# A recurrent attention kernel: the norm chain's small operations behind the last two joins, one attend behind the last growth

### What does this kernel compute?

```python
def _attn_ref(q, k, v, beta):          # 4 x 8 heads, 768 tokens, 48 wide
    k_n = k / (np.linalg.norm(k, axis=-1, keepdims=True) + 1e-06)
    for t in range(S):
        y[:, :, t] = q_t @ state
        v_old = k_t @ state
        state = state + beta_t * outer(k_t, v_t - v_old)
```

### What does the change do?

On VectorE the three parts of the norm chain leave their places at the end of levels 4, 5 and 6. The first goes behind the join and the right side of level 5, the second behind the join of level 6, the third behind the low part of level 6. On TensorE the attend of the second lane goes from ahead of the last growth to behind it.

```diff
                     if prepare and lv == NL - 2:
                         right_side(q, 0)
                         right_side(q, 1)
+                    if parts and lv == NL - 2:
+                        parts[0]()
+                    if parts and lv == NL - 1:
+                        parts[1]()
                     if prepare and lv == NL - 1:
                         low_part(q, 0)
                         low_part(q, 1)
-                    if parts and lv > L0 + 1:
-                        parts[lv - L0 - 2]()
+                    if parts and lv == NL - 1:
+                        parts[2]()
...
                     elif advance and lv == NL - 1:
                         attend(i, 0)
-                        attend(i, 1)
 
                 for lv in range(L0 + 1, NL):
...
                     if prepare:
                         grow(q, lv, 0)
                         grow(q, lv, 1)
+                if advance:
+                    attend(i, 1)
```

### What does the profiler show before the change?

The page is one execution under the profiler, slowest core; times in us unless marked ns, Lnnn a source line. Parts: engine busy times, 40 slices in busy tenths (PEclk is TensorE's granted clock), DMA queues, the critical chain, the costliest instruction groups (busy, mean ns, idle before and its releaser), DMA issues. The chain is left out here.

```text
span 908.4 us, 18889 instructions
## 1 busy us (share of the span) xinstructions
PE 813.1 (90%) x7618; PEld 705.5 (78%) x7618; DVE 564.2 (62%) x1018; ACT 389.4 (43%) x794; POOL 284.2 (31%) x418
## 2 busy tenths in 40 slices
PE   1389899998999999589999999999579999999998
PEld 1388788887888888578888888888557888888886
DVE  7968887788887867574263363363496636474442
ACT  5546755567555675352231241140144324243321
POOL 5956678666786551040020020020260000000000
PEclk9989999999999999899999999999879999999999
DMA  4513443234331353140000000000000000000000
GB/s 115 146 40 66 96 101 83 62 66 97 100 71 39 68 149 119 45 165 1 1 0 0 0 0 0 0 1 1 1 0 1 35 8 27 36 1 35 1 35 35
DMA packets 24446, 41.99 MB, mean 46 GB/s; under 512 B 9904, under 2 KB 14640, under 8 KB 23216
## 3 DMA queue, kind: packets, MB, share of 16 engines
q1 hardware_dynamic: 24368, 40.90, 16.7%
HBM read 34.30 MB, written 4.72 MB: 43 GB/s over the span
## 5 line engine op out<-in xcount | busy, mean ns | idle before, releaser
L659 ACT ACTIVATE joined<-bank 128x512 f16<-128x512 f32 x96 | 53.8, 593 | 112.8 <-PE bank L772 112.8
L1167 POOL TENSOR_TENSOR rstd<-vareps,neg_half 128x1 f32<-128x1 f32 x24 | 23.7, 986 | 193.7 <-DVE vareps L1189 193.7
L1430 ACT ACTIVATE kr<-bank 128x512 f32<-128x512 f32 x48 | 28.4, 594 | 96.6 <-PE bank L927 96.6
L1520 DVE TENSOR_TENSOR sq<-kr 128x512 f32<-128x512 f32 x48 | 35.4, 739 | 52.4 <-ACT kr L1430 52.1
L925 PE MATMUL bank<-w_in_hi,x_tile_hi 128*128 128x512 f32 x144 | 57.4, 399 | 9.8 <-DVE x_tile_lo L1177 9.8
L664 ACT ACTIVATE inv_t<-bank 128x512 f16<-128x512 f32 x120 | 65.3, 606 | 0.4 <-PE bank L776 0.4
L484 DVE TENSOR_TENSOR joined<-bank,level_mask 128x512 f16<-128x512 f32 x96 | 62.7, 685 | 4.1 <-PE bank L760 2.9
L354 POOL TENSOR_TENSOR ib<-neg_b,id 128x512 f16<-128x512 f32 x46 | 58.2, 1293 | 18.3 <-DVE neg_b L475 15.7
L749 PE MATMUL bank<-kq 48*128 48x128 f32 x384 | 31.7, 311 | 33.2 <-DMA kq<-in_kq 19.5
L760 PE MATMUL bank<-joined,ib 128*128 128x64 f16 x960 | 47.4, 195 | 14.4 <-POOL ib L354 8.8
L1150 ACT ACTIVATE gT_hi<-bank 128x512 fp32r<-128x512 f32 x24 | 13.9, 597 | 108.0 <-PE bank L1063 108.0
(11 more groups left out here) (176 smaller groups left out, 2236.2 us busy)
## 6 DMA issues: line engine op xcount, KB each, us to landing
kq<-in_kq SPq DMA_DIRECT2D x24, 384.0 KB, 6.0
k_row<-in_k_row SPq DMA_DIRECT2D x12, 512.0 KB, 4.2
raw<-in_k_block SPq DMA_DIRECT2D x12, 384.0 KB, 3.9
v_row<-in_v_row SPq DMA_DIRECT2D x12, 384.0 KB, 3.5
out_dram<-o_sb SPq DMA_DIRECT2D x6, 768.0 KB, 3.3
raw<-in_w_sg SPq DMA_DIRECT2D x1, 2304.0 KB, 8.8
raw<-in_w_in SPq DMA_DIRECT2D x3, 512.0 KB, 5.8
raw<-in_w_k SPq DMA_DIRECT2D x1, 1536.0 KB, 6.5
```

What stands on the lines that cost most here:

```text
L659: nc.scalar.activation(blocks(inv[q % 2][:, lane], lv, 0), packed(bank_a[lane], lv), ACT.Copy).then_inc(inv_ready[lane], 1)
L1430: nc.scalar.activation(kr[:, f % 2, :], banks.of("k", n.KF * t + f)[:, 0:TC], ACT.Relu).then_inc(k_read, 1)
L1520: nc.vector.tensor_tensor(sq[:, f % 2, :], kr[:, f % 2, :], kr[:, f % 2, :], ALU.mult).then_inc(sq_ok, 1)
```

### How long did it take before?

| | |
|---|---|
| median of 3 runs | 909.74 us (909.35 to 910.35) |
| profiled execution, its own time | 910.22 us |
| its span in the trace | 908.4 us |
| TensorE matmul busy | 813.1 us (90%) |
| VectorE busy | 564.2 us (62%) |
| ScalarE busy | 389.4 us (43%) |
| GpSimd busy | 284.2 us (31%) |

### What happened to the run time?

The edit saved 1.0% of the run time.

The changed kernel takes 901.92 us, the median of five runs (898.28 to 902.25), against 909.74 us before. The ratio is 0.9898, with a 95% interval of 0.9875 to 0.9922: faster by 7.8 us. The profiled execution took 901.92 us, its span 900.1 us against 908.4 us. A second measurement, on another chip, gave 900.79 against 909.08 us, ratio 0.9902 (0.9886 to 0.9919).

The account below looks back on a forecast made before the run. Steps set by TensorE's order bound the kernel until about 370 us, the next gram waiting for ScalarE's last copy in nine. 909.7 less 3.9 us of join waits and a little for earlier ones gave 905.6 us, range 902.5 to 909.5.

Parts of the forecast that it names:

- the later attend buys nothing: TensorE, end of step: holding the second attend back gains nothing, since the gram waits for ScalarE's gapless copies.
- the last join has room for the four operations: VectorE, level 6: 1.38 us now ahead of the last join costs little; one attend covers most, ScalarE's copy comes last.
- The way to a slower kernel: Last join so late that the last growth releases the gram: 0.4 us in ten steps, 913.5 us; slower 0.07.
- The price of the four operations: VectorE ahead of the level-5 join: the norm chain's first four operations take 1.38 us, from 187.74 to 189.12.
- The sum, 909.7 less 3.9 and a little: Whole kernel: 909.7 less 3.9 us of level-5 growth waits, a little for waits ahead of 100 us: 905.6 us.
- The path: ScalarE's level-5 copies wait for the level-5 growth, so its stretch and the next gram move forward by each wait removed.

### Why was the prediction wrong in size?

The prediction was 905.6 us, faster by 4.1; the kernel took 901.9, faster by 7.8, just below the range of 902.5 to 909.5 us. The direction and the place were right, the size was not.

**Main cause of the gain.** VectorE worked off the first four small operations of the norm chain (the norms of the keys of a later tile) ahead of the level-5 join, its masking of one level of the inverse, at a time when GpSimd ran its three products of neighbouring keys, and each of the first three could last until the product beside it ended. In the step with the longest wait they took 1.29, 0.94 and 0.52 us, where each takes 0.17 or 0.18 without the products. The join came late, and TensorE's level-5 growth, which multiplies what the join writes, waited up to 1.51 us. Two runs show it. With only those four operations moved behind the join the kernel took 902.2 us; with them left in the old place and only GpSimd's products left out it took 901.8 us (908.9 before in both comparisons).

**That the later attend buys nothing (right for the steps, open for the clock).** It was argued that the gram, TensorE's first work in the next step, waits for ScalarE's last copy, so that earlier work on TensorE is of no use. With the norm chain moved alone the steps at full clock take 27.41 us, as in the full change, though TensorE then idles 1.21 us ahead of the gram and not 1.07. The attend moved alone gave 907.1 against 908.9 us. In its profile the steps with equal waits are no shorter (28.10 against 28.09 us); what is shorter are two steps that had a stretch of half clock before and have none here. Whether the attend's place prevents such stretches was not shown.

**That the last join has room for the four operations (right).** Moved alone they stand ahead of the last join together with the second part of the chain, 1.62 us in all, and the steps still take 27.41 us. In the full change the second part ends with 0.72 us to spare in VectorE's wait for the high half of the right side. The way to a slower kernel, a last growth that waits for the last join, did not come about. (Its price, 0.4 us in ten steps on top of 909.7, is 913.7 us and not 913.5.)

**The price of the four operations (wrong as a reason).** They were taken at 1.38 us, from one step. From the first of them to the join it is 0.91 us with the products left out, and up to 3.13 us beside them. The prediction saw only their place ahead of the join; in that place without the products they make no matmul wait.

**The sum, 909.7 less 3.9 and a little (the step that failed).** It took the 3.9 us of idle time that the list of waits gives to the level-5 growth as the whole gain, with 0.2 us for waits ahead of 100 us. The path was right: what the growth gained reached the next gram. The size was not, and TensorE's clock was put at nothing. No row shows a wait of this growth between 60 and 100 us, and the first gram that waited starts at 51.76 us before and after, so nothing was gained ahead of it. The lengths of the steps, from gram to gram, show two terms more:

- The six steps with such a wait became 5.42 us shorter, not 3.9: about 0.25 us more each. (In a second pair of profiles it was 5.15 us, with waits of 3.53.) In one of them the timeline gives the growth 0.23 us of idle time, but from the start of the matmuls ahead of it, the keys' products, to the growth it took 2.23 us before and 1.84 after, 0.39 us less. The profile counts idle time from the modelled end of the matmuls ahead, and where the growth follows them at once it starts 0.16 us before that end. From the growth to the gram there were another 0.12 us (5.77 against 5.65): with the join late, the growth of the second lane (the second batch of heads) followed the first by 0.60 us and not 0.47, and no matmul row showed that as idle time.
- Two steps without any wait became 2.78 us shorter. They were 28.8 us long because TensorE's granted clock was half (1.2 GHz) for most of 4 us in each. They were taken for clean steps, and one of them was even the step from which the prediction read VectorE and ScalarE. In that one the slow clock also hid the late join: with the attend moved alone the like step had no such stretch, a wait of 0.39 us for the join, and 28.09 us. So some 0.7 of the 2.78 us belong to the join again and some 2.1 to the clock. In two profiles of the kernel before these stretches are in the same two steps, and in two of the kernel after there are none; why the change removes them was not shown.

Against this the first step became 0.99 us longer: the half clock at its start lasted 10.2 us in place of 6.8. So it did in all three profiles in which the second part of the chain stands behind the last join, and in none of the five others; the way from one to the other was not shown. And 1.1 us were gained behind the steps, from a cause that is open. Together that is the 8.3 us between the spans.

### What carries over to other kernels?

A small operation that sits in front of a join is priced by its length in every step, not in one: where the same 16-element operation takes 0.17 us in one place and 1.29 in another, look at what the neighbouring engine runs at that moment, and move either of the two. Read a gain from the length of whole steps, start to start of the same instruction, beside the idle times in the rows; the row missed 1.5 of 5.4 us here. And look at the granted clock of the step that is taken as the clean one: a step at half clock can hide a wait.

### What did the runs show of the hardware?

VectorE operations that read only on-chip buffers waited for GpSimd: with GpSimd at its products the first three took up to 1.36, 0.94 and 0.52 us in the two profiles of the kernel before, without them 0.17, 0.18 and 0.17. In the step with the longest wait each ended 0.03 us behind a product. The profile counts this wait as the operation's own time, not as idle time. The joins, which read the accumulator banks and one buffer, took 1.29 us for two whether the products ran beside them (130.29 us in the kernel after, products from 128.51 to 131.45) or were left out.

The Trainium skill says this on the page "SBUF — State Buffer", section "Who interferes with whom": a VectorE operation with two inputs in SBUF contends with a GpSimd operation that reads SBUF, and an operation with at most one such input, outside the two-port modes, does not contend. Its section "SBUF: two separate sides" adds that the one that starts first holds the shared ports for its whole length while the other is blocked. This case's traces agree, with 1.29 us against 0.17 for the first operation, which reads two inputs, and 1.29 us in both cases for the joins. The third operation, with one input, was held up too (0.52 against 0.17 us); whether it ran in a two-port mode no trace here shows.

The half-clock stretches in the middle of a busy part were not expected: behind a gram each made its step 1.3 to 1.4 us longer than a step at full clock without a wait (28.74 to 28.81 against 27.41 us), and the one behind a growth's wait only about 0.2.
